# Decay attention, mixture of experts and a dense layer on one core: the routing is worked out by pairs of tiles inside the attention, and each expert gathers and turns its own 232 rows

### What does this kernel compute?

```
# decay attention: q, k, v (2, 8, 768, 64), in blocks of 64 positions
for b in range(nb):
    intra = einsum('bhic,bhjc->bhij', qb, kb) * Dmask;  intra = einsum('bhij,bhjd->bhid', intra, vb)
    inter = einsum('bhid,bhde->bhie', qb * lam_pow, kv_state)
    out[:, :, sl] = intra + inter
    kv_state = lam_block * kv_state + einsum('bhsd,bhse->bhde', kb * rev_pow, vb)
x = out.transpose(0, 2, 1, 3).reshape(1536, 512)

# top-1 mixture: w_gate (512, 8), w1 (8, 512, 1024), w2 (8, 1024, 512)
logits = x @ w_gate;  expert_idx = argmax(logits, axis=1)
gate_w = softmax(logits)[arange(N), expert_idx]
for e in range(8):
    out[mask_e] = gate_w[mask_e, None] * (relu(x[mask_e] @ w1[e]) @ w2[e])

# dense layer: w_in (512, 2048), w_out (2048, 512)
h = x @ w_in;  y = (h - tanh(h)) @ w_out
```

### What does the change do?

The routing is worked out for two tiles at a time while the attention goes on: the one-hot of a pair, the rank of each token within its expert (10 products with `tri` and `ones` for a pair), and a product of one-hot rows that adds the token numbers to a table of 232 rows for each of the 8 experts (8 products for a pair). The gate becomes a column of the stored row (528 values in place of 512), so rows are stored two tiles later than before and after their gate. After the last tile only the last pair is left. The sorted copy of all rows is gone: each expert gathers its own window of 128 and 104 rows, which ScalarE multiplies by the gate column and TensorE turns. The window of expert `e + 1` is asked for by GpSimd in unit 1 of expert `e` (that of experts 0 and 1 before expert 0), multiplied in unit 2, turned in units 3 and 4. The positions for the output are written to HBM by 12 indirect transfers of token numbers in units 2 to 13 and read back in expert 4. The loop over experts is written out. The tails and tables for tokens past the 232nd of an expert are changed along with it.

```diff
+    XW = DM + 16
+    XB = 8
+    UNITS = E * JT
+    ROWS = [P, WIN - P]
...
 
-            expert(0, 0, first=True)
-            with eng.Fori(0, (E - 2) // 2) as i:
-                for s in range(2):
-                    expert(2 * i + 1 + s, (1 + s) % 2)
-
+            for e in range(E - 1):
+                expert(e)
             eng.wait_ge(ov_step, OV_KNOWN)
             n_ov = eng.value_load(ov_n[0:1, 0:1], min_val=0, max_val=OV)
-            expert(E - 1, (E - 1) % 2, last=True)
+            expert(E - 1)
             return n_ov
 
...
                 sp.wait_ge(x_ready, t + 1)
-                sp.dma_start(x_dram.ap()[in_tile(t):in_tile(t) + P], x_sb[:, t % UN]).then_inc(x_stored[t % UN], 16)
+                sp.wait_ge(gate_ready, t + 1)
+                sp.dma_start(x_dram.ap()[in_tile(t):in_tile(t) + P], x_sb[:, t % XB]).then_inc(x_stored[t % XB], 16)
...
                 load_qk(t)
-                store_x(t - UN)
 
                 sp.wait_ge(update_done, t - UN + 1)
                 load_kv(t)
+                if t >= UN + 2:
+                    store_x(t - UN - 2)
 
...
+                    if e == 0 and j == STG - 1:
+                        for t in range(NT - UN - 2, NT):
                             store_x(t)
-
-            expert_loads(0, True)
-            with sp.Fori(1, E) as e:
+                    if e == E // 2 and j == 0:
+                        sp.wait_ge(id_stored, 16 * NT)
+                        sp.dma_start(tokid[:], id_dram.ap().rearrange("(i p) o -> p (i o)", p=P),
+                                     allow_slow_non_contiguous=True).then_inc(tokid_in, 16)
+
+            for e in range(E):
                 expert_loads(e)
...
+            def gather(ids, b, i, arrived):
+                pool.indirect_dma_start(
+                    out=xr[0:ROWS[i], b, i, :], out_offset=None, in_=x_dram.ap(),
+                    in_offset=bass.IndirectOffsetOnAxis(ap=ids, axis=0)).then_inc(arrived, 16)
+
+            def window(e):
+
+                ge(pool, turned, 2 * (e - 1))
+                for i in range(2):
+                    gather(window_id[0:ROWS[i], i, e:e + 1], e % 2, i, xr_in[e % 2])
+
+            for u in range(XB):
+                pool.wait_ge(x_stored[u], 16 * len(range(u, NT, XB)))
+            pool.wait_ge(windows_ready, 1)
+            window(0)
             w2_low(0, 0)
...
+            window(1)
+
+            def store_ids(t):
+                pool.wait_ge(dense_ready, 1)
                 pool.indirect_dma_start(
-                    out=x_sorted[:, t, :], out_offset=None, in_=x_dram.ap(),
-                    in_offset=bass.IndirectOffsetOnAxis(ap=tokid[:, t:t + 1], axis=0)).then_inc(gathered[t], 16)
-
-            for t in range(LEAD):
-                gather(t)
-
-            def expert(e, side, first=False, last=False):
+                    out=id_dram.ap(), out_offset=bass.IndirectOffsetOnAxis(ap=dense_at[:, t:t + 1], axis=0),
+                    in_=token_no[:, t:t + 1], in_offset=None).then_inc(id_stored, 16)
+
+            def expert(e):
...
+                    unit = JT * e + j
+                    if unit + 1 < UNITS:
+                        w2_low((j + 1) % JT, unit + 1)
+                    if j == 1 and 0 < e < E - 1:
+                        window(e + 1)
+                    if 2 <= unit < 2 + NT:
+                        store_ids(unit - 2)
...
                 act.copy(x_T[:, t % 2].rearrange("p k t -> p (k t)"), psX).then_inc(xT_ready, 1)
+
+            def exps(g):
+                act.wait_ge(shift_ready, g + 1)
+                tiles = slice(2 * g, 2 * g + 2)
+                act.activation(logit_exp[:, tiles], logit_shift[:, tiles], ACT.Exp).then_inc(exp_ready, 1)
...
+                    act.wait_ge(arrivals, value)
+                    rows_in = xr[0:ROWS[i], b, i]
+                    act.mul(rows_in[:, 0:DM], rows_in[:, 0:DM], rows_in[:, DM:DM + 1]).then_inc(scaled, 1)
+
+            def take(b, i, n):
+                act.wait_ge(turned, n)
...
                     hidden(j, unit)
-                    if first:
-                        scale(LATER[j])
-                    if not (last and j + 2 >= JT):
-                        w1_high(j + 2, unit + 2, arrived(e, j + 2))
-                    if not (last and j + 1 >= JT):
+                    if unit + 2 < UNITS:
+                        w1_high(j + 2, unit + 2)
+                    if unit + 1 < UNITS:
                         ge(act, second_done, unit)
-                        w2_high(j + 1, unit + 1, arrived(e, j + 1))
-                    if first:
-                        take(LATER[j])
-                    if j == 1 and not first:
-                        y_out(JT * e, off, 1 - side, e - 1)
-                    if j == (JT - 1 if first else 3):
+                        w2_high(j + 1, unit + 1)
+                    if j == 1 and e:
+                        y_out(JT * e, off, (e - 1) % 2, e - 1)
+                    if e + 1 < E:
+                        if j == 2:
+                            scale((e + 1) % 2, xr_in[(e + 1) % 2], 32 * ((e + 1) // 2 + 1))
+                        if j in (3, 4):
+                            take((e + 1) % 2, j - 3, 2 * (e + 1) + j - 2)
+                    if j == 5:
...
+                return a.rearrange("p (t a) -> p t a", a=1).to_broadcast([P, n, E])
+
             def logits(t):
+
+                ranked, named = t >= 2 and t % 2 == 0, t >= 3 and t % 2
                 dve.wait_ge(logits_done, t + 1)
-                dve.tensor_copy(logit[:, t, :], psG).then_inc(logit_ready, 1)
...
+                first.then_inc(logit_ready, 1)
+
+            def pair(g):
+                return slice(2 * g, 2 * g + 2)
+
+            def route(g):
+
+                tiles = pair(g)
+                dve.wait_ge(logit_ready, tiles.stop)
+                step(dve.tensor_reduce(logit_max[:, tiles], logit[:, tiles, 0:E], AX.X, ALU.max))
+                dve.tensor_tensor(logit_shift[:, tiles], logit[:, tiles, 0:E], bc(logit_max[:, tiles], 2),
+                                  ALU.subtract).then_inc(shift_ready, 1)
+                dve.wait_ge(shift_ready, g + 1)
+                ranks = rank_no[:, :].rearrange("p (a e) -> p a e", a=1).to_broadcast([P, 2, E])
+                step(dve.scalar_tensor_tensor(tied[:, tiles], logit_shift[:, tiles], 0.0, ranks, ALU.is_equal, ALU.mult))
+                step(dve.tensor_reduce(best[:, tiles], tied[:, tiles], AX.X, ALU.max))
+                dve.tensor_tensor(one_hot[:, tiles], tied[:, tiles], bc(best[:, tiles], 2), ALU.is_equal).then_inc(hot_ready, 1)
+
+            def add_up(g):
...
+                dve.tensor_tensor(id_parts[:, g % 2, :, 0], one_hot[:, pair(g)], tile_part[:, pair(g)], ALU.mult)
+                dve.tensor_scalar(id_parts[:, g % 2, :, 1], one_hot[:, pair(g)], token_part[:, 0:1], None,
+                                  ALU.mult).then_inc(id_parts_ready, 1)
...
+            def places(g, t):
+
+                tiles = pair(g)
+                if t < NT:
+                    dve.wait_ge(logit_ready, t + 1)
+                rank = logit[:, t, E:3 * E].rearrange("p (t e) -> p t e", e=E)
+                step(dve.tensor_tensor(place_of[:, tiles], rank, one_hot[:, tiles], ALU.mult))
+                step(dve.tensor_reduce(place[:, tiles], place_of[:, tiles], AX.X, ALU.add))
+                ge(dve, id_done, g - 1)
+                dve.tensor_tensor(in_row[:, g % 2], row_no[:, :].rearrange("p (a r) -> p a r", a=1).to_broadcast([P, 2, WIN]),
+                                  place[:, tiles].rearrange("p (t a) -> p t a", a=1).to_broadcast([P, 2, WIN]),
+                                  ALU.is_equal).then_inc(in_row_ready, 1)
+
+            def gates(g):
+
+                tiles = pair(g)
+                u = tiles.start % XB
+                dve.wait_ge(exp_ready, g + 1)
+                step(dve.tensor_reduce(exp_sum[:, tiles], logit_exp[:, tiles], AX.X, ALU.add))
+                step(dve.tensor_scalar(exp_sum[:, tiles], exp_sum[:, tiles], 1e-9, None, ALU.add))
+                for t in range(tiles.start, tiles.stop):
+                    ge(dve, x_stored[t % XB], 16 * (t // XB))
+                dve.reciprocal(x_sb[:, u:u + 2, DM:DM + 1],
+                               exp_sum[:, tiles].rearrange("p (t a) -> p t a", a=1)).then_inc(gate_ready, 2)
 
...
+                if t == B:
+                    dve.wait_ge(consts, 9)
+                if t and t % 2 == 0:
+                    route(t // 2 - 1)
+                    add_up(t // 2 - 1)
+                    split_ids(t // 2 - 1)
+                if t >= 3 and t % 2:
+                    places((t - 3) // 2, t - 1)
+                    gates((t - 3) // 2)
             logits(NT - 1)
-
-            def bc(a):
...
+            last_pair = GROUPS - 1
+            route(last_pair)
+            gates(last_pair)
+            split_ids(last_pair)
+            dve.wait_ge(rank_done, 1)
+            step(dve.tensor_copy(logit[:, NT, E:3 * E], bank[:, 6, E:3 * E]))
```

(131 more changed lines are left out.)

412 lines of the change are left out of this document (159 added, 253 removed).

### What did one profiled run look like?

How to read it: one execution, slowest core, us unless ns; L and a number is a source line. 1 busy time by engine, 2 the same in 40 slices (tenths; PEclk the granted TensorE clock), 3 DMA queues, 4 the chain that set the end, 5 groups by cost and what they waited for, 6 DMA issues and landing times.

```text
span 541.5 us, 10842 instructions
## 1 busy us (share of the span) xinstructions
PE 511.0 (94%) x3948; PEld 453.6 (84%) x3949; DVE 365.9 (68%) x513; ACT 257.0 (47%) x467; POOL 318.8 (59%) x263
## 2 busy tenths in 40 slices
PE   5999749899999999999899999999999999999994
PEld 4999649899999999999788888888888888888883
DVE  7433276764545636456289999979987775997771
ACT  1222317765666657566265545454534344543431
POOL 4767046644544444444279898977855553865553
PEclk9999959999999999999899999999999999999998
DMA  8888326666775776756350000001100000100002
GB/s 319 303 309 309 128 82 201 205 201 211 220 236 190 227 231 195 232 175 227 123 197 2 1 0 1 1 1 39 40 0 1 1 0 1 59 21 0 1 1 77
DMA packets 32410, 64.56 MB, mean 119 GB/s; under 512 B 3696, under 2 KB 7792, under 8 KB 32368
## 3 DMA queue, kind: packets, MB, share of 16 engines
q1 hardware_dynamic: 30448, 57.71, 32.0%
q0 software_dynamic: 1920, 6.29, 3.4%
HBM read 57.69 MB, written 6.29 MB: 118 GB/s over the span
## 4 chain that ended last, share of the span: by engine, by line
PE 89%; DVE 4%; DMA 2%; issue 2%; ACT 1%; POOL 1%; SPq 0%; ACTq 0%; DVEq 0%; POOLq 0%
PE bank L318 26%; PE bank L320 25%; PE bank L319 25%; PE bank L1156 2%; PE bank L1131 2%; DMA wst<-in_w_dram 2%; PE bank L1142 2%; PE bank L1178 1%; PE bank L1242 1%; PE bank L1168 1%; PE bank L1185 1%; PE bank L1317 1%; POOL out_dram L650 1%; PE bank L345 1%; ACT x_h L742 0%
## 5 line engine op out<-in xcount | busy, mean ns | idle before, releaser
L608 POOL TENSOR_TENSOR w_l<-wst,w_h 128x512 fp32r<-128x512 f32 x64 | 84.4, 1319 | 101.4 <-ACT w_h L713 101.3
L658 POOL TENSOR_SCALAR big<-h_sq 128x512 uint8<-128x512 f32 x48 | 80.3, 1673 | 39.7 <-ACT h_sq L797 39.5
L671 POOL TENSOR_TENSOR g_l<-g,g_h 128x512 fp32r<-128x512 f32 x48 | 63.9, 1330 | 45.5 <-ACT g_h L807 45.5
L318 PE MATMUL bank<-wo_h,g_h 128*128 128x512 f32 x192 | 75.4, 392 | 0.0
L320 PE MATMUL bank<-wo_l,g_h 128*128 128x512 f32 x192 | 75.1, 391 | 0.0
L319 PE MATMUL bank<-wo_h,g_l 128*128 128x512 f32 x192 | 74.6, 389 | 0.0
L320 PE MATMUL bank<-x_l,win_h 128*128 128x512 f32 x188 | 74.3, 395 | 0.0
L318 PE MATMUL bank<-x_h,win_h 128*128 128x512 f32 x188 | 73.9, 393 | 0.0
L319 PE MATMUL bank<-x_h,win_l 128*128 128x512 f32 x188 | 73.7, 392 | 0.0
L318 PE MATMUL bank<-xs_h,w_h 128*128 (+1 forms) x256 | 70.9, 277 | 2.6 <-DVE xs_l L1037 1.4
L318 PE MATMUL bank<-h_h,w_h 128*128 128x232 f32 x256 | 71.3, 279 | 1.4 <-DVE h_l L1021 1.2
(11 more groups left out here) (159 smaller groups left out, 1098.0 us busy)
## 6 DMA issues: line engine op xcount, KB each, us to landing
wst<-in_w_dram SPq DMA_DIRECT2D x128, 256.0 KB, 3.7
qk_in<-in_qk_t_dram SPq DMA_DIRECT2D x12, 512.0 KB, 6.0
kv_in<-in_kv_dram SPq DMA_DIRECT2D x12, 512.0 KB, 5.2
win<-in_w_in_dram SPq DMA_DIRECT2D x8, 512.0 KB, 4.5
wo<-in_w_out_dram SPq DMA_DIRECT2D x8, 512.0 KB, 9.6
token_rows<-x_sb SPq DMA_DIRECT2D x12, 256.0 KB, 3.2
x_sorted<-token_rows,tokid POOLq DMA_INDIRECT x12, 4.1
out_dram<-rows,tokid POOLq DMA_INDIRECT x12, 3.1
```

What stands on the lines that cost most here:

```text
L318: pe.matmul(dst, lh, rh, start=start, stop=False, skip_group_check=True)
L608: pool.tensor_tensor(w2_l[:, j % STG], wst2[:, j % STG], w2_h[:, j % 2].bitcast(F32), ALU.subtract).then_inc(w2l_ready, 1)
L658: pool.tensor_scalar(big[:, f % 2], h_sq[:, f % 2], T * T, None, ALU.is_ge).then_inc(big_ready, 1)
L671: pool.tensor_tensor(g_l[:, f % 2], g[:, f % 2], g_h[:, f % 2].bitcast(F32), ALU.subtract).then_inc(gl_ready, 1)
```

### What were the times without the change?

| what | value |
|---|---|
| median of 3 runs (lowest to highest) | 543.93 us (543.25 to 544.01) |
| the profiled execution's own time | 543.28 us |
| its span in the profile | 541.5 us |
| mean granted TensorE clock | 0.98 |
| TensorE busy | 511.0 us (94%) |
| VectorE, ScalarE, GpSimd busy | 365.9, 257.0, 318.8 us |

### What happened to the run time?

Change in run time: +8.7%.

The changed kernel takes 594.5 us (median of 10 runs, 587.46 to 751.06) against 543.97 us of the kernel before (median of 10 runs): a ratio of 1.0874, 95% interval 1.0819 to 1.0929. The profiled execution has a span of 595.3 us (its own time is 597.08 us).

What follows compares the result with a forecast made beforehand. TensorE was taken to bound both the attention and the experts, waiting only in the routing between them. Terms of -3.5 (tail), +3 (attention) and +16 (late gathers) summed to 559 us; predicted 558 us, range 544 to 567.

Steps and rivals of the forecast that it cites:

- the large term: Experts 1 to 6: ScalarE waits in unit 2 for gathered rows, TensorE loses 2.5 to 3 us in each, about 16 us.
- the price of the late gather: Experts 1 to 6: TensorE loses some 2.5 to 3 us in each of six, about 16 us in the sum.
- low part ready at 190.2, wanted at 187: Expert shown: low part of unit 3's hidden values ready at 190.2 us, while TensorE wants it at about 187.
- the 5.1 us from the first gather's issue to the second one's use: Experts 1 to 6: two gathers asked for at 183.0 bring their rows at 188.1, as timed at 73.71 to 78.77.
- a little more if its clock drops: Experts 1 to 6: an unsized addition to the about 16 us that TensorE loses, should its clock drop.
- The attention: Attention: 18 small TensorE products for each of five pairs, at 0.04 us each, add about 3 us.
- The routing's end: Tail after attention: window numbers at about 69.3 us in place of 72.8, last stored rows much the same time; saves 3.5 us.
- the 8.8 us from the numbers to the first product: Between routing and experts: the first product still comes 8.8 us after the numbers are ready.
- The first expert's waits and the added turns: First expert: waits go and turns become a little more; taken as even, no term in the sum.

### Why was the prediction wrong?

**What made the kernel slower.** The main cause is the late gather. Each expert's window is asked for in unit 1 of the expert ahead, ScalarE waits for it in unit 2, and TensorE, whose next instruction is the turn of these rows, waits for ScalarE: six times, 3.1 to 5.6 us. After each such wait its clock is at half for a while. With the window asked for one expert earlier, and nothing else changed, the kernel took 562.2 us against 594.5, and the experts 194.2 us against 233.6. The second cause is 12 indirect writes of 4-byte token numbers that run beside the weight loads of the first two experts: without them, and with the earlier window, the kernel took 548.5 us (1.0053 of the kernel before, in place of 1.0242) and the experts 185.7 us, what they took before the change. The third is the attention, 5.5 us longer in the trace of the changed kernel.

**The direction and the mechanism of the large term were right.** I forecast that ScalarE would stand waiting for the gathered rows in unit 2 of experts 1 to 6 and that TensorE would run dry there. It did, six times, and TensorE's idle time in the experts grew by 26.8 us. One detail was otherwise: I had TensorE wait for the hidden values behind ScalarE's multiplications; it stopped sooner, at the turn, which waits for the multiplied rows themselves.

**The step that failed is the price of the late gather,** and a second term was missing. The forecast was 558 us with 567 as the upper end; 594.5 was measured. The late gather stood in the sum at 16 us, six times 2.5 to 3 us; asking for it earlier gave back 39.4 us of experts.

First, the idle time. A wait was put at 2.5 to 3 us of TensorE, though my own times (low part ready at 190.2, wanted at 187) gave 3.2. The six waits at the turn were 22.3 us, 5.6 in expert 1 and 3.1 to 3.9 in the others, and the short waits for the hidden values behind them 3.4. I took the 5.1 us from the first gather's issue to the second one's use from a place in the kernel where no weights were being loaded. In expert 1, beside the weight loads and the writes of token numbers, the same stretch took 8.8 us (120.36 to 129.18), and 6.3 to 7.1 us in experts 2 to 6, where no token numbers are written.

Second, and the larger part, "a little more if its clock drops" stood for what was 14 us at least and 18.7 at most. At every wait the granted clock goes to 1.2 GHz, for 6.8 us at the first five and 3.4 us at the last, and then back to 2.4 GHz: in expert 1, 27 products in the six us after the wait, 57 in the six after those. With the wait filled by products that do no work the rows came nearly as late, the clock stayed up, and the kernel took 580.6 us in place of 594.5. The Trainium skill, "TensorE: Matmul & The Clock Gate", section "HAM oscillation — how this bites in real kernels", describes this pattern, a wait for data that lets the clock fall so that the next stretch of work starts slow, again and again; this trace agrees, once for each of six experts. The kernel before had shown me the price in its own routing, where the clock was at half from 66 to 79 us, and I left it out of the sum.

Third, the writes of token numbers had no term at all. I had the 12 transfers in the diff and priced them neither on GpSimd nor on the DMA engines. In the kernel with the earlier window they cost about 8.5 us of experts (194.2 to 185.7). What the traces show of the way is a slower feed of weights: with them the DMA engines were busy 0.92 of the time and moved 167 GB/s in 120 to 140 us, without them 0.71 and 231. The Trainium skill, "DMA: Bandwidth & Descriptors", section "Specifications", states that a transfer under 512 bytes makes the DMA engine read, modify and write. The runs here show the long packets and that they go with the writes; they don't show that step.

**The attention.** Forecast: 3 us for 18 small products in each of five pairs (at the 0.04 us of the forecast the 90 products make 3.6). Measured: 5.5 us in the trace of the changed kernel. With VectorE's steps of the pairs taken out and the products left in, six tiles took 29.1 us, against 27.2 before and 31.1 after, so that the products' share, 1.9 us for the three pairs in these tiles, was near what I had said, and VectorE's share, 2.0 us, was missing. I had only TensorE on the books there. VectorE gains 16 steps a pair, of which up to five last 0.6 to 1.0 us, and its slack is gone: beside GpSimd's products, a step of 16 elements took 0.98 us that takes 0.17 us without them. Storing the rows two tiles later, to free the loads behind the stores, left the six tiles at 31.1 us and changed the time by 1.1 us, less than its runs differ among themselves.

**The routing's end.** Forecast: 3.5 us shorter. It was 1.5. I had put the window numbers at 69.3; they were there at 74.8, later by the 5.5 us of the longer attention, so that this step was right. Wrong was that the 8.8 us from the numbers to the first product stay: they became 10.9. GpSimd asked for the first rows only at 76.66. It also waits for the last stores of rows, which now wait for their gate; SyncE issued the last at 73.7, and such a store takes 3.1 us to land (median). I had seen that wait and taken it as no later than the numbers. The rest of the 2.1 us was not traced; TensorE's clock stood at half until 91.4, where in the kernel before it was back from about 79 on.

**What was right in the small.** The first expert's waits and the added turns were taken as even. With the two causes removed the experts took 185.7 us against 185.2.

Taken off one after the other, the gather's delay gives back 39.4 of the 48.5 us in the experts and the writes another 8.5. The order matters: the 8.5 us were measured with the late gather out of the way, and in the changed kernel itself part of what the writes cost probably lies within the wait of expert 1 (5.6 us against 3.1 to 3.9 in the others). So they can't be added to the 25.7 us of waits and the 14 to 18.7 us of clock. Not settled: how much the attention's clock varies from run to run (its last gate product came between 68.8 and 74.8 us in traces that all had the same attention code), and why the experts were slower still, 207.1 us, in the kernel where most gathered rows were the same row and the token numbers went to consecutive places.

### What carries over to other kernels?

When a transfer is asked for and waited for in the same stretch of an in-order engine's program, price it by its landing under the load of that stretch, not by its landing on a quiet queue, and look at what stands behind the wait on that engine. Waits of TensorE of 3 to 6 us cost more than half as much again through the clock here (at least 14 us on top of 22.3); asking one expert earlier, into a buffer that is already free, took one line here and brought back 32 us. Before small steps are moved under another stage, add them up on every engine of that stage and look at which of its neighbours they are slowed by; and count small writes by what they do to the large loads beside them.

### What did the runs show of the hardware?

- VectorE steps with two operands in SBUF waited for a running GpSimd product to end: `SCALAR_TENSOR_TENSOR` of 16 elements took 0.98 us beside one and 0.17 us without; reductions of the same size took 0.17 us in both. A `TENSOR_SCALAR` of 2 elements was held up as well, 0.83 us in place of 0.17. The Trainium skill, "SBUF — State Buffer", section "Who interferes with whom", says that a VectorE instruction with two SBUF inputs contends with a GpSimd instruction that reads SBUF, that the loser is blocked for the whole instruction, and that reductions never contend on this chip. The trace agrees in all three. For the `TENSOR_SCALAR` the section allows it in a two-port mode alone; which mode it ran in, no run here shows.
- With 4-byte indirect writes, 128 to a transfer, beside them, packets of the weight loads took up to 3.6 us (4.5 us in the changed kernel). Without the writes the longest packet of the kernel took 1.7 us, and 1.3 us in the kernel before.
- With idle stretches of 3.1 to 5.6 us, TensorE's clock went to 1.2 GHz, for 6.8 us at five of them and 3.4 us at the sixth; the same stretches filled with products of no use left it at 2.4 GHz.
